# Pooled attention with a token mixer: a fourth score bank, a new order of each tile's work, and unrolled loops

## The chip, the cores and the metric

The kernel runs on one core of a Trainium2 chip. The metric is the device time of one execution in microseconds (us); lower is better. TensorE (PE) multiplies matrices and writes to PSUM, a memory of eight banks; VectorE (DVE), ScalarE (ACT) and GpSimd (POOL) work element by element, and GpSimd does not touch PSUM here. SyncE (SP) issues the loads and stores. Each engine takes its instructions in the order of its own program; between engines only semaphores set an order.

## The reference, cut to what matters

```python
q_pool = q.reshape(B, H, S // 2, 2, D).mean(axis=3)      # B=4, H=8, S=1152, D=64
scores = scale * np.matmul(q_pool, k.transpose(0, 1, 3, 2))
scores = scores - np.max(scores, axis=-1, keepdims=True)
attn = np.exp(scores)
attn = attn / (np.sum(attn, axis=-1, keepdims=True) + 1e-09)
x = np.matmul(attn, v)                                   # heads side by side: (4, 576, 512)
h = x.transpose(0, 2, 1) @ U @ V                         # a mixer over the 576 positions, rank 32
u = x + h.transpose(0, 2, 1)
out = u + np.maximum(u @ w_ch1, 0.0) @ w_ch2             # 512 -> 2048 -> 512
```

## The kernel before, in words

There are two stages, each a block of the program: attention, and then the mixer with the two-layer network (`mlp`). The change touches the attention stage; in the second one only the names of PSUM banks become views of others.

Every fp32 operand of a product is split into a rounded high part and the low rest, and the products of the parts are added up in PSUM.

The 32 heads are worked in 16 pairs, `i`. A pair has 2 x 576 = 1152 pooled queries, cut into nine tiles `t` of 128 (`NQT`); tile 4 (`MIX`) holds 64 queries of each head. Counted over all pairs, tile `g` is 9`i` + `t`, 144 in all. A head has 1152 keys, three chunks `c` of 384 (`C3`). For each tile:

- `scores` (L302, matmuls on L322): for each of three chunks two matmuls of 384 columns (four in tile 4), into the three banks of `ps_scores`. They wait until ScalarE has read the tile before out of those banks (`probs_head` for the first two, `probs_ready` for the third).
- `row_max` (VectorE, L474 and L479): one maximum for each chunk, and the negated maximum of the three.
- `softmax` (ScalarE, L418): two exponentials, over 768 and 384 keys, each with a row sum, into `probs`. The first is called the head here, the second the tail. Between tiles there are three `probs` buffers, but one set of score banks.
- `turn_probs` (L335): for each chunk three transposes of 128x128 into one of the three banks of `ps_probs`.
- `cut_probs` on ScalarE (L424) copies a turned chunk to its high part, and on VectorE (L485) takes the low rest. The next tile's `turn_probs` of the same chunk waits for the latter (`pT_lo`).
- `values` (L350): a window `w` of 288 queries takes 18 matmuls of 288 columns, done as two halves of 9, each half in one tile. There are four windows to a pair. After the second half ScalarE's `copy_out` (L434, L435) reads the bank `ps_out`.

When the four windows of a pair have been copied, GpSimd adds their two parts (`add_out`, L261), TensorE turns the sum (`turn_out` L363, `turn_last` L369) into the bank `ps_x`, and VectorE multiplies it by the inverse row sums into `X` (`normalise`, L523). VectorE also adds the row sums (L492) and inverts them (L499), in three groups to a pair, between the three maxima and the negated one.

The order of the work is written out by hand. In tile `t` of the loop the engines go through:

- TensorE: `scores` of the next tile; `turn_probs` of chunk 2 of the tile before; chunk 0 of this tile; nine value matmuls (in all tiles but `t` = 4); chunk 1 of this tile.
- ScalarE: `cut_probs` of chunks 1 and 2 of the tile before, and of chunk 0 of this one; both exponentials of the next tile; in four tiles (`t` = 1, 3, 6, 8) `copy_out`.
- VectorE: the maxima of the next tile; the three cuts in ScalarE's order; `normalise` at `t` = 5, the rest at `t` = 6.
- GpSimd, as straight code for all pairs: keys, queries and values of the next heads are split as soon as `scores_full` or `out_full` says that the old ones are no longer read.

TensorE, ScalarE and VectorE run pair 0 and pair 15 as code of their own and the 14 between in a hardware loop (`each_pair`, L158). SP issues the loads of later heads as GpSimd frees their buffers. PSUM holds `trio` (2 x 3 banks) and `solo` (2 x 1).

Of the kernel before, what the change touches and what calls it, by code (L numbers as in the profile page):

```python
# [5 lines left out]
ALU = mybir.AluOpType  # L6
# [9 lines left out]
def pooled_attention_mixer(  # L16
# [50 lines left out]
    with ExitStack() as whole:  # L67
# [10 lines left out]
        trio = [whole.enter_context(nc.psum_tensor(f"trio{n}", [P, 3, BANK], F32)) for n in range(2)]  # L78
        solo = [whole.enter_context(nc.psum_tensor(f"solo{n}", [P, BANK], F32)) for n in range(2)]
# [17 lines left out]
        with ExitStack() as ctx:  # L97
# [16 lines left out]
            row_sum = sb("row_sum", [P, 2, NQT])  # L114
            inv_sum = sb("inv_sum", [P, NQT])

            ps_scores, ps_probs = trio
            ps_out, ps_x = solo
# [21 lines left out]
            x_turned, x_last = sem("x_turned"), sem("x_last")  # L140
            x_head, x_ready = sem("x_head"), sem("x_ready")
            uv_zero, uv_in, v_ab_hi, v_ab_cut = sem("uv_zero"), sem("uv_in"), sem("v_ab_hi"), sem("v_ab_cut")
            sum_safe, inv_ready = sem("sum_safe"), sem("inv_ready")
# [14 lines left out]
            def each_pair(eng, body):  # L158
                body(0, True, False)
                with eng.Fori(1, PAIRS - 1) as i:  # L160
                    body(i, False, False)
                body(PAIRS - 1, False, True)
# [53 lines left out]
            def _(pool):  # L216
# [45 lines left out]

                nc.gpsimd.memset(o_hi[:, :], 0.0).then_inc(o_zero, 1)
                nc.gpsimd.memset(o_lo[:, :], 0.0).then_inc(o_zero, 1)

                def pair(i, first, last):
# [6 lines left out]
                    if not first:  # L273
                        pool.wait_ge(out_full, 4 * i - 2)
# [12 lines left out]
                    cut_values(1, i)  # L287

                for i in range(PAIRS):
                    pair(i, i == 0, i == PAIRS - 1)  # L290

# [6 lines left out]
                add_out(PAIRS - 1)  # L298

            @block.tensor  # L300
            def _(pe):
                def scores(i, t, first=False):  # L302

                    if t == 0:
                        pe.wait_ge(k_cut[0], i + 1)
                        pe.wait_ge(q_cut[0], i + 1)
                    if t == MIX:
                        pe.wait_ge(k_cut[1], i + 1)
                        pe.wait_ge(q_cut[1], i + 1)
                    if not first:  # L310
                        pe.wait_ge(probs_head, tiles(i, t))
# [4 lines left out]
                    for c in range(3):  # L316
                        if c == 2 and not first:
                            pe.wait_ge(probs_ready, tiles(i, t))
                        n = 0
                        for x, col in parts:  # L320
                            for part in range(2):
                                mm = pe.matmul(ps_scores[:, c, 0:C3], qT[part][:, col:col + P],  # L322
                                               kT[x][:, c * C3:(c + 1) * C3],
                                               start=(n == 0), stop=(n == 2 * len(parts) - 1))
                                n += 1
                        mm.then_inc(scores_full, 1)

                def turn_probs(i, t, c, first):

                    pe.wait_ge(probs_head if c < 2 else probs_ready, tiles(i, t) + 1)  # L330
                    if not (first and t == 0):
                        pe.wait_ge(pT_lo, 3 * tiles(i, t) - 2 + c)
                    for n in range(3):
                        kt = 3 * c + n
                        mm = pe.transpose(ps_probs[:, c, n * P:(n + 1) * P],  # L335
                                          probs[t % 3][:, kt * P:(kt + 1) * P], ident[:, :])
                    mm.then_inc(probs_turned, 1)

                def values(i, w, half, first):

                    x = w // 2
                    if half == 0:
# [3 lines left out]
                        if not (first and w == 0):  # L346
                            pe.wait_ge(out_copied, 4 * i + w)
# [8 lines left out]
                def turn_out(i, first=False):  # L356


                    pe.wait_ge(o_added, i + 1)
                    if not first:  # L360
                        pe.wait_ge(x_ready, i)
                    for n in range(XB - 1):
                        mm = pe.transpose(ps_x[:, n * P:(n + 1) * P], o_hi[:, (n + 1) * P:(n + 2) * P], ident[:, :])  # L363
                    mm.then_inc(x_turned, 1)

                def turn_last(i):

                    pe.wait_ge(x_head, i + 1)
                    pe.transpose(ps_x[:, 0:P], o_hi[:, 0:P], ident[:, :]).then_inc(x_last, 1)  # L369
# [3 lines left out]
                scores(0, 0, first=True)  # L373

                def pair(i, first, last):
                    for t in range(NQT):
                        if t < NQT - 1:
                            scores(i, t + 1)
                        elif not last:
                            scores(i + 1, 0)  # L380
                        if t > 0 or not first:
                            before = (i, t - 1) if t > 0 else (i - 1, NQT - 1)
                            turn_probs(*before, 2, first)
                        turn_probs(i, t, 0, first)
                        if t == 5 and not first:
                            turn_out(i - 1)
                        if t == 6 and not first:
                            turn_last(i - 1)
                        if t < 4 and not first:
                            values(i - 1, 2 + t // 2, t % 2, False)  # L390
                        if t > 4:
                            values(i, (t - 5) // 2, (t - 5) % 2, first)
                        turn_probs(i, t, 1, first)

                each_pair(pe, pair)
                turn_probs(PAIRS - 1, NQT - 1, 2, False)

# [3 lines left out]
                values(PAIRS - 1, 2, 0, False)  # L401
                values(PAIRS - 1, 2, 1, False)
                mix_low(pe, 0, 3)
                values(PAIRS - 1, 3, 0, False)
                values(PAIRS - 1, 3, 1, False)
                for t in range(4, NQT):
                    mix_low(pe, 0, t)
                turn_out(PAIRS - 1)
                turn_last(PAIRS - 1)

            @block.scalar
            def _(act):
                def softmax(i, t, first=False):
                    act.wait_ge(max_ready, tiles(i, t) + 1)
                    if t >= 3 or not first:
                        act.wait_ge(probs_turned, 3 * tiles(i, t) - 6)
                    for n, (lo, hi, done) in enumerate([(0, 2, probs_head), (2, 3, probs_ready)]):
                        nc.scalar.activation(probs[t % 3][:, lo * C3:hi * C3].rearrange("p (c n) -> p c n", n=C3),  # L418
                                             ps_scores[:, lo:hi, 0:C3], ACT.Exp, bias=neg_max[:, t:t + 1],
                                             accum_out=row_sum[:, n, t:t + 1]).then_inc(done, 1)  # L420

                def cut_probs(i, t, c):
                    act.wait_ge(probs_turned, 3 * tiles(i, t) + c + 1)
# [4 lines left out]
                def copy_out(i, w, first=False):  # L428
# [3 lines left out]
                    if not first:  # L432
                        act.wait_ge(x_last, i)
# [3 lines left out]

                act.wait_ge(q_added, 1)
                nc.scalar.activation(qT[0][:, q_span(0)], q_sum[:, :], ACT.Copy, scale=SCALE).then_inc(q_hi[0], 1)
                act.wait_ge(o_zero, 2)  # L440
                softmax(0, 0, True)

                def pair(i, first, last):
                    for t in range(NQT):
                        if t > 0 or not first:
                            before = (i, t - 1) if t > 0 else (i - 1, NQT - 1)
                            cut_probs(*before, 1)
                            cut_probs(*before, 2)
                        cut_probs(i, t, 0)
                        if t < NQT - 1:  # L450
                            softmax(i, t + 1, first)
                        elif not last:
                            softmax(i + 1, 0, first)
                        if t in (1, 3) and not first:
                            copy_out(i - 1, 2 + t // 2, False)
                        if t in (6, 8):
                            copy_out(i, (t - 5) // 2, first)

                each_pair(act, pair)
                for c in (1, 2):  # L460
                    cut_probs(PAIRS - 1, NQT - 1, c)
# [4 lines left out]
            def _(dve):  # L466
# [4 lines left out]
                def row_max(i, t, between=None):  # L471
                    for c in range(3):
# [3 lines left out]
                    if between is not None:  # L476
                        between()
# [23 lines left out]
                def between_max(i, t, first):  # L501


                    if t == 6:
                        add_sums(i, 0)
# [394 lines left out]
```

## Time and profile before

| | us |
|---|---|
| median of three runs | 1002.92 (1002.66 to 1002.99) |
| the profiled execution | 1001.73 |
| its span in the trace | 999.9 |
| first exponential of tile 0 begins | 13.94 |
| first exponential of tile 143 begins | 550.28 |
| the second stage's first load is issued | 569.52 |

Busy shares of the span: TensorE 95% (its weight loads 86%), VectorE 58%, ScalarE 52%, GpSimd 38%. A row of the timeline gives the start, the busy time, the engine, the line, the operation with what it writes and reads, and a count; in brackets, the idle time before it and whose event ended that. Consecutive equal instructions are merged into one row. Matmuls overlap, so that the distance between two starts, not the duration of one, is what a matmul takes up in a row of them.

### The profile page before, as it was taken

Reading aid. Unit: us, or ns where it says so; the run is one execution under the profiler, and the core shown is the slowest. Engines: PE = TensorE matmul, PEld = TensorE weight load, DVE = VectorE, ACT = ScalarE, POOL = GpSimd, SP = SyncE. Lnnn points to the kernel's source line nnn. Section 1 sums busy time; section 2 is a strip of 40 time slices with the busy share of each in tenths; the row PEclk is TensorE's granted clock in tenths of the full one; section 3 lists DMA queues with packets and bytes.
Section 4 is the critical chain, followed back from the end, with each engine's and each line's share of the span. In section 5 each row is a group of like instructions: output and inputs, shape, how many; then the busy total and the mean of one; then the engine's idle time right before and its main releaser. Section 6 shows DMA issues by size and latency. Waiting matters only on the chain. (4 is left out here: it accounts for less than half of the span.)

```text
span 999.9 us, 17197 instructions
## 1 busy us (share of the span) xinstructions
PE 953.2 (95%) x5648; PEld 856.1 (86%) x5648; DVE 579.3 (58%) x1353; ACT 521.4 (52%) x1276; POOL 383.7 (38%) x294
## 2 busy tenths in 40 slices
PE   4899999999999999999999999999999999999998
PEld 3788888888888888888888679999899999999997
DVE  5888988898889888988898362122121221221211
ACT  3788878888878888888888344111111111111110
POOL 5645865585568556855773075100000000000000
PEclk9999999999999999999999999999999999999999
DMA  8324422442244225422420180000000100100000
GB/s 201 79 56 104 118 59 71 106 108 69 59 118 106 66 64 118 101 64 71 118 58 2 51 286 1 1 32 1 1 32 1 31 0 0 32 0 0 32 1 32
DMA packets 26526, 61.28 MB, mean 61 GB/s; under 512 B 5632, under 2 KB 9728, under 8 KB 26496
## 3 DMA queue, kind: packets, MB, share of 16 engines
q1 hardware_dynamic: 26496, 60.90, 23.4%
q8 instruction: 17, 0.28, 0.1%
q14 instruction: 13, 0.11, 0.0%
HBM read 56.16 MB, written 4.72 MB: 61 GB/s over the span
## 5 line engine op out<-in xcount | busy, mean ns | idle before, releaser
L474 DVE TENSOR_REDUCE part_max<-trio 128x1 f32<-128x384 f32 x432 | 217.1, 550 | 66.6 <-PE trio L322 61.9
L424 ACT ACTIVATE pT_hi<-trio 128x384 fp32r<-128x384 f32 x432 | 192.8, 493 | 86.4 <-PE trio L335 84.9
L418 ACT ACTIVATE probs<-trio,neg_max 128x768 f32<-128x768 f32 (+1 forms) x288 | 211.5, 746 | 14.7 <-DVE neg_max L479 14.7
L485 DVE TENSOR_TENSOR pT_lo<-trio,pT_hi 128x384 fp32r<-128x384 f32 x432 | 212.8, 547 | 2.1 <-ACT pT_hi L424 2.1
L829 DVE SCALAR_TENSOR_TENSOR hT<-trio,hT 128x384 fp32r<-128x384 f32 x96 | 53.5, 558 | 274.4 <-ACT hT L773 274.4
L335 PE MATMUL trio<-ident,probs 128*128 128x128 f32 x1296 | 191.2, 275 | 20.6 <-DVE pT_lo L485 20.6
L773 ACT ACTIVATE hT<-trio 128x384 fp32r<-128x384 f32 x96 | 47.3, 492 | 306.1 <-PE trio L675 306.1
L335 PEld LDWEIGHTS trio<-ident,probs 128*128 128x128 f32 x1296 | 153.9, 141 | 36.2 <-DVE pT_lo L485 24.4
L686 PE MATMUL trio<-w_hi,hT 128*128 128x512 f32 x576 | 179.1, 392 | 0.0
L675 PE MATMUL trio<-uT_hi,w_hi 128*128 128x384 f32 x384 | 131.1, 341 | 0.0
L675 PE MATMUL trio<-uT_lo,w_hi 128*128 128x384 f32 x384 | 129.4, 337 | 0.0
L675 PE MATMUL trio<-uT_hi,w_lo 128*128 128x384 f32 x384 | 128.8, 335 | 0.0
L686 PEld LDWEIGHTS trio<-w_hi,hT 128*128 128x128 f32 x576 | 106.8, 188 | 18.1
L686 PE MATMUL trio<-w_lo,hT 128*128 128x512 f32 x288 | 113.9, 395 | 0.0
L322 PE MATMUL trio<-kTA,qT_hi 128*128 128x384 f32 x240 | 90.5, 377 | 16.4 <-DVE qT_lo L550 10.8
L261 POOL TENSOR_TENSOR o_hi<-o_hi,o_lo 128x640 f32<-128x640 f32 x16 | 24.6, 1540 | 185.9 <-ACT o_lo L435 185.9
L322 PE MATMUL trio<-kTB,qT_hi 128*128 128x384 f32 x240 | 87.6, 365 | 4.1 <-ACT probs L418 2.6
L322 PE MATMUL trio<-kTA,qT_lo 128*128 128x384 f32 x240 | 82.0, 342 | 0.0
L350 PE MATMUL solo<-pT_hi,v_partsB 128*128 128x288 f32 x288 | 81.2, 305 | 0.1
L350 PE MATMUL solo<-pT_hi,v_partsA 128*128 128x288 f32 x288 | 81.1, 304 | 0.0
L350 PE MATMUL solo<-pT_lo,v_partsA 128*128 128x288 f32 x288 | 80.9, 304 | 0.0
L322 PE MATMUL trio<-kTB,qT_lo 128*128 128x384 f32 x240 | 80.8, 337 | 0.0
(75 smaller groups left out, 1469.9 us busy)
## 6 DMA issues: line engine op xcount, KB each, us to landing
q_raw<-in_q_dram SPq DMA_DIRECT2D x64, 288.0 KB, 5.1
k_rawA<-in_k_dram SPq DMA_DIRECT2D x32, 288.0 KB, 4.3
k_rawB<-in_k_dram SPq DMA_DIRECT2D x32, 288.0 KB, 4.3
w_raw<-in_moe_w_ch_dram SPq DMA_DIRECT2D x16, 512.0 KB, 9.7
v_rawA<-in_v_dram SPq DMA_DIRECT2D x16, 288.0 KB, 2.7
v_rawB<-in_v_dram SPq DMA_DIRECT2D x16, 288.0 KB, 2.8
out_dram<-X SPq DMA_DIRECT2D x16, 256.0 KB, 2.1
out_dram<-X SPq DMA_DIRECT2D x4, 128.0 KB, 2.4
```

Source lines behind the costliest of these rows:

```text
L261: nc.gpsimd.tensor_tensor(o_hi[:, :], o_hi[:, :], o_lo[:, :], ALU.add).then_inc(o_added, 1)
L322: mm = pe.matmul(ps_scores[:, c, 0:C3], qT[part][:, col:col + P], kT[x][:, c * C3:(c + 1) * C3], start=(n == 0), stop=(n == 2 * len(parts) ...
L335: mm = pe.transpose(ps_probs[:, c, n * P:(n + 1) * P], probs[t % 3][:, kt * P:(kt + 1) * P], ident[:, :])
L350: mm = pe.matmul(ps_out[:, 0:WIN], v_parts[x][:, kt, :], pT[part][:, kt, w * WIN:(w + 1) * WIN], start=(kt == 0 and part == 0), stop=(kt = ...
L418: nc.scalar.activation(probs[t % 3][:, lo * C3:hi * C3].rearrange("p (c n) -> p c n", n=C3), ps_scores[:, lo:hi, 0:C3], ACT.Exp, bias=neg_ ...
L424: nc.scalar.activation(pT[0][:, 3 * c:3 * c + 3, t * P:(t + 1) * P], ps_probs[:, c, 0:C3].rearrange("p (n m) -> p n m", n=3), ACT.Copy).th ...
L474: nc.vector.tensor_reduce(part_max[:, t, c:c + 1], ps_scores[:, c, 0:C3], AX_X, ALU.max).then_inc(max_part, 1)
L485: nc.vector.tensor_tensor(pT[1][at], ps_probs[:, c, 0:C3].rearrange("p (n m) -> p n m", n=3), pT[0][at].bitcast(F32), ALU.subtract).then_i ...
L675: mm = pe.matmul(ps_h[:, f % 2, 0:C3], w1[a][:, dt, f * P:(f + 1) * P], uT[s][b][:, dt, :], start=(dt == 0 and n == 0), stop=(dt == ND - 1 ...
L686: mm = pe.matmul(ps_acc[:, n, :], hT[:, a, f % 2, n * P:(n + 1) * P], w2[b][:, f, :], start=(f == 0 and e == 0), stop=(f == NF - 1 and e = ...
L773: nc.scalar.activation(hT[:, 0, f % 2, :], ps_h[:, f % 2, 0:C3], ACT.Relu).then_inc(h_hi, 1)
L829: nc.vector.scalar_tensor_tensor(out=hT[:, 1, f % 2, :], in0=ps_h[:, f % 2, 0:C3], scalar=0.0, in1=hT[:, 0, f % 2, :].bitcast(F32), op0=AL ...
```

## The change

PSUM becomes two groups of four banks. The score banks are four: chunk number 0 is now the last 384 keys and alternates between banks 2 and 3 from tile to tile, and chunks 1 and 2 (the other 768 keys) have banks 0 and 1. The pair loop of TensorE, ScalarE and VectorE becomes straight code over all 144 tiles. The order of each tile's work changes on all three. The output of a pair is turned in two parts (three blocks at `t` = 4, two at `t` = 5) in bank 1 of `ps_probs`, from where ScalarE copies it into a new SBUF buffer (`stage_out`); GpSimd normalises from there and adds the row sums; the inverse is taken once for a pair on VectorE. `row_sum` is doubled. Windows of values move to other tiles. At the end of the stage VectorE adds the last pair's parts and normalises from PSUM. Its core:

```diff
-            ps_scores, ps_probs = trio
-            ps_out, ps_x = solo
+            ps_scores, ps_probs, ps_out = quad[0], quad[1][:, 0:3, :], quad[1][:, 3, :]
+            def bank(g, c):
+                return 2 + g % 2 if c == 0 else c - 1
+            def keys(c):
+                return slice(2 * C3, S) if c == 0 else slice((c - 1) * C3, c * C3)
+            TURN_ORDER = [(1, 2, 3), (4, 0)]
+            def window_at(t):
+                return {4: (0, 0, 0), 5: (0, 0, 1), 6: (0, 1, 0), 7: (0, 1, 1),
+                        8: (0, 2, 0), 0: (1, 2, 1), 1: (1, 3, 0), 2: (1, 3, 1)}.get(t)
...
             @block.tensor
+                def scores(g, c):
+                    i, t = divmod(g, NQT)
+                    if c == 0:
...
+                        if g > 1:
+                            pe.wait_ge(probs_ready, g - 1)
+                    elif g > 0:
+                        pe.wait_ge(probs_head, g)
...
+                for g in range(LAST + 1):
+                    i, t = divmod(g, NQT)
+                    turning = t - TURN_AT if i > 0 and t in (TURN_AT, TURN_AT + 1) else None
+                    if g < LAST:
+                        scores(g + 1, 0)
+                    if g > 0:
+                        turn_probs(g - 1, 2)
+                    if turning is not None:
+                        pe.wait_ge(o_added, i)
+                        pe.wait_ge(pT_lo, 3 * g - 1)
+                        turn_out(i - 1, turning, 1)
+                    if g < LAST:
+                        scores(g + 1, 1)
+                        scores(g + 1, 2)
+                    if window_at(t) is not None:
+                        late, w, half = window_at(t)
+                        if i >= late:
+                            values(i - late, w, half)
+                    turn_probs(g, 0)
+                    if turning is not None:
+                        pe.wait_ge(x_staged, 2 * i - 1 + turning)
+                    turn_probs(g, 1)
+                turn_probs(LAST, 2)
...
             @block.scalar
+                for g in range(LAST + 1):
+                    i, t = divmod(g, NQT)
+                    exp_head(g)
+                    if g > 0:
+                        cut_probs(g - 1, 2)
+                    if i > 0 and t in (TURN_AT, TURN_AT + 1):
+                        stage_out(i - 1, t - TURN_AT)
+                    if window_at(t) is not None:
+                        late, w, half = window_at(t)
+                        if half == 1 and i >= late:
+                            copy_out(i - late, w)
+                    exp_tail(g)
+                    cut_probs(g, 0)
+                    cut_probs(g, 1)
+                cut_probs(LAST, 2)
...
             @block.vector
+                for g in range(LAST + 1):
+                    i, t = divmod(g, NQT)
+                    if g > 0:
+                        cut_probs(g - 1, 0)
+                    if g < LAST:
+                        part_of_max(g + 1, 0)
+                    if g > 0:
+                        cut_probs(g - 1, 1)
+                        cut_probs(g - 1, 2)
+                    if g < LAST:
+                        part_of_max(g + 1, 1)
+                        part_of_max(g + 1, 2)
+                        row_max(g + 1)
+                    if i > 0 and t == TURN_AT:
+                        invert(i - 1)
...
             @block.gpsimd
+                    if not first:
+                        normalise(i - 1)
```

The last two lines stand behind `cut_values(1, i)`; `add_sums(i - 1)` stands behind `cut_queries(1, i)`. `exp_head` is the exponential over 768 keys (chunks 1 and 2), `exp_tail` that over 384 (chunk 0). After the last tile TensorE does the second half of window 2 and both halves of window 3, between the same `mix_low` products as before, and turns the last pair's output.

## Rows read from the trace of the kernel before

**Rows 1.** Windows: us, PE, PEld, DVE, ACT, POOL busy, PEclk, DMA share, GB/s.
```profile
13.94:48.70 34.76, 28.24 (x171) 24.80 (x171) 26.89 (x62) 24.69 (x64) 24.74 (x21) 1.00 0.44 107
...
250.90:284.63 33.73, 32.21 (x220) 29.39 (x218) 29.69 (x75) 27.76 (x71) 21.62 (x18) 1.00 0.35 88
...
550.28:569.52 19.24, 17.32 (x89) 11.95 (x87) 5.45 (x17) 6.01 (x16) 1.53 (x1) 1.00 0.00 0
```
**Rows 2.** Waits of pair 250.90 to 284.63: total us, times, longest us.
```profile
PEld trio L322 <- ACT probs L418: 2.3, 8, 0.4
```
**Rows 3.** Timeline of one tile (its period, and the value matmuls behind), three engines.
```profile
254.41 0.90 ACT L418 ACTIVATE probs<-trio,neg_max 128x768 f32<-128x768 f32 x1
255.31 0.57 ACT L418 ACTIVATE probs<-trio,neg_max 128x384 f32<-128x384 f32 x1
255.46 0.44 PE L322 MATMUL trio<-kTA,qT_hi 128*128 128x384 f32 x1
...
256.11 1.49 DVE L474 TENSOR_REDUCE part_max<-trio 128x1 f32<-128x384 f32 x3 [0.36 <-PE trio L322]
256.27 0.34 PE L322 MATMUL trio<-kTA,qT_hi 128*128 128x384 f32 x1
...
256.63 0.82 PE L335 MATMUL trio<-ident,probs 128*128 128x128 f32 x6
257.16 0.88 ACT L424 ACTIVATE pT_hi<-trio 128x384 fp32r<-128x384 f32 x2 [0.81 <-PE trio L335]
257.20 0.38 PE L350 MATMUL solo<-pT_lo,v_partsB 128*128 128x288 f32 x1
257.42 0.29 PE L350 MATMUL solo<-pT_hi,v_partsB 128*128 128x288 f32 x1
...
257.63 0.16 DVE L479 TENSOR_REDUCE neg_max<-part_max 128x1 f32<-128x3 f32 x1
257.92 0.91 ACT L418 ACTIVATE probs<-trio,neg_max 128x768 f32<-128x768 f32 x1
...
258.47 0.49 PE L335 MATMUL trio<-ident,probs 128*128 128x128 f32 x3
```
**Rows 4.** Timeline of PE: first and ninth of tile 4's twelve score matmuls.
```profile
262.53 0.44 PE L322 MATMUL trio<-kTA,qT_hi 128*128 128x384 f32 x1
...
264.03 0.33 PE L322 MATMUL trio<-kTA,qT_hi 128*128 128x384 f32 x1
```
**Rows 5.** Timeline of PE: scores that follow three transposes without a wait.
```profile
274.06 0.49 PE L335 MATMUL trio<-ident,probs 128*128 128x128 f32 x3
274.30 0.42 PE L322 MATMUL trio<-kTB,qT_hi 128*128 128x384 f32 x1
```
**Rows 6.** Timeline: a copy_out and what follows it; a copy_out released by TensorE.
```profile
259.50 0.40 ACT L434 ACTIVATE o_hi<-solo 64x288 f32<-64x288 f32 x1
...
260.34 1.25 ACT L424 ACTIVATE pT_hi<-trio 128x384 fp32r<-128x384 f32 x3
...
553.15 0.30 PE L350 MATMUL solo<-pT_lo,v_partsA 128*128 128x288 f32 x1
...
553.48 0.41 ACT L434 ACTIVATE o_hi<-solo 64x288 f32<-64x288 f32 x1 [0.50 <-PE solo L350]
```
**Rows 7.** Timeline: VectorE's cuts, and the transposes that the first of them releases.
```profile
250.71 1.47 DVE L485 TENSOR_TENSOR pT_lo<-trio,pT_hi 128x384 fp32r<-128x384 f32 x3
...
251.31 0.55 PE L335 MATMUL trio<-ident,probs 128*128 128x128 f32 x3 [0.23 <-DVE pT_lo L485]
```
**Rows 8.** Timeline of POOL: the one sum of a pair's output, and its wait.
```profile
268.49 1.54 POOL L261 TENSOR_TENSOR o_hi<-o_hi,o_lo 128x640 f32<-128x640 f32 x1 [11.11 <-ACT o_lo L435]
```
**Rows 9.** Timeline of PE: two of the first score matmuls; the stage's last turn.
```profile
11.57 0.52 PE L322 MATMUL trio<-kTA,qT_hi 128*128 128x384 f32 x1
...
11.89 0.52 PE L322 MATMUL trio<-kTA,qT_lo 128*128 128x384 f32 x1
...
568.40 0.33 PE L369 MATMUL solo<-ident,o_hi 128*128 128x128 f32 x1 [0.98 <-DVE X L523]
```

More of the change, by code:

```diff
@@ L77, in pooled_attention_mixer @@
         u_ab = under_hidden.enter_context(nc.sbuf_tensor("u_ab", [P, NQT, 2, RR], F32))
-        trio = [whole.enter_context(nc.psum_tensor(f"trio{n}", [P, 3, BANK], F32)) for n in range(2)]
-        solo = [whole.enter_context(nc.psum_tensor(f"solo{n}", [P, BANK], F32)) for n in range(2)]
+        quad = [whole.enter_context(nc.psum_tensor(f"quad{n}", [P, 4, BANK], F32)) for n in range(2)]
+        trio = [quad[n][:, 0:3, :] for n in range(2)]
+        solo = [quad[n][:, 3, :] for n in range(2)]
         def x_tile(t, g):
@@ L297, in _ @@
                 pool.wait_ge(v_ab_cut, 1)
-                add_out(PAIRS - 1)
             @block.tensor
             def _(pe):
[L302 to L311, printed above, removed]
+                def scores(g, c):
+                    i, t = divmod(g, NQT)
+                    if c == 0:
+                        if t == 0:
+                            pe.wait_ge(k_cut[0], i + 1)
+                            pe.wait_ge(q_cut[0], i + 1)
+                        if t == MIX:
+                            pe.wait_ge(k_cut[1], i + 1)
+                            pe.wait_ge(q_cut[1], i + 1)
+                        if g > 1:
+                            pe.wait_ge(probs_ready, g - 1)
+                    elif g > 0:
+                        pe.wait_ge(probs_head, g)
                     if t == MIX:
@@ L315, in scores, with turn_probs @@
                         parts = [(0 if t < MIX else 1, qcol(t))]
[L316 to L332, printed above, removed]
+                    n = 0
+                    for x, col in parts:
+                        for part in range(2):
+                            mm = pe.matmul(ps_scores[:, bank(g, c), 0:C3], qT[part][:, col:col + P],
+                                           kT[x][:, keys(c)], start=(n == 0), stop=(n == 2 * len(parts) - 1))
+                            n += 1
+                    mm.then_inc(scores_full, 1)
+                def turn_probs(g, c):
+                    pe.wait_ge(probs_head if c < 2 else probs_ready, g + 1)
+                    if g > 0:
+                        pe.wait_ge(pT_lo, 3 * g - 2 + c)
                     for n in range(3):
@@ L335, in turn_probs, with values @@
                         mm = pe.transpose(ps_probs[:, c, n * P:(n + 1) * P],
-                                          probs[t % 3][:, kt * P:(kt + 1) * P], ident[:, :])
+                                          probs[g % 3][:, kt * P:(kt + 1) * P], ident[:, :])
                     mm.then_inc(probs_turned, 1)
-                def values(i, w, half, first):
+                def values(i, w, half):
                     x = w // 2
@@ L345, in values @@
                         pe.wait_ge(pT_lo, 3 * (tiles(i, last_tile) + 1))
-                        if not (first and w == 0):
+                        if i > 0 or w > 0:
                             pe.wait_ge(out_copied, 4 * i + w)
@@ L354, in values, with turn_out @@
                         mm.then_inc(out_full, 1)
[L356 to L363, printed above, removed]
+                def turn_out(i, n, into):
+                    for m, b in enumerate(TURN_ORDER[n]):
+                        mm = pe.transpose(ps_probs[:, into, m * P:(m + 1) * P], o_hi[:, b * P:(b + 1) * P], ident[:, :])
@@ L364, in turn_out @@
                     mm.then_inc(x_turned, 1)
-                def turn_last(i):
-                    pe.wait_ge(x_head, i + 1)
-                    pe.transpose(ps_x[:, 0:P], o_hi[:, 0:P], ident[:, :]).then_inc(x_last, 1)
                 pe.wait_ge(ident_set, 1)
                 pe.wait_ge(zeros_set, 2)
[L373 to L393, printed above, removed]
@@ L395, in _ @@
-                each_pair(pe, pair)
-                turn_probs(PAIRS - 1, NQT - 1, 2, False)
+                for c in range(3):
+                    scores(0, c)
+                for g in range(LAST + 1):
[20 more added lines that the diff above has]
+                    turn_probs(g, 1)
@@ L400, in _ @@
                     mix_low(pe, 0, t)
[L401 to L402 removed]
+                values(PAIRS - 1, 2, 1)
                 mix_low(pe, 0, 3)
[L404 to L405 removed]
+                values(PAIRS - 1, 3, 0)
+                values(PAIRS - 1, 3, 1)
                 for t in range(4, NQT):
                     mix_low(pe, 0, t)
[L408 removed]
@@ L409, in _ @@
-                turn_last(PAIRS - 1)
+                pe.wait_ge(o_added, PAIRS)
+                pe.wait_ge(pT_lo, 3 * LAST + 2)
+                turn_out(PAIRS - 1, 0, 1)
+                pe.wait_ge(pT_lo, 3 * LAST + 3)
+                turn_out(PAIRS - 1, 1, 2)
             @block.scalar
             def _(act):
[L413 to L420, printed above, removed]
@@ L440, in _ @@
                 act.wait_ge(o_zero, 2)
[L441 to L461, printed above, removed]
+                for g in range(LAST + 1):
+                    i, t = divmod(g, NQT)
+                    exp_head(g)
[11 more added lines that the diff above has]
+                cut_probs(LAST, 2)
                 for w in range(2, 4):
@@ new lines, in normalise_last, with scaled @@
+                def normalise_last(i):
+                    def scaled(rows, tile, count, into, at, x):
+                        n0, n1 = rows
+                        src = ps_probs[n0:n1, into, 0:C3].rearrange("p (t x d) -> p t x d", x=2, d=D)
+                        return nc.vector.tensor_tensor(
+                            X[n0:n1, tile:tile + count, i, :], src[:, at:at + count, x, :],
+                            inv_sum[n0:n1, tile:tile + count, None].broadcast_to([n1 - n0, count, D]), ALU.mult)
+                    dve.wait_ge(inv_ready, i + 1)
+                    dve.wait_ge(x_turned, 2 * i + 1)
+                    scaled((0, P), 1, 3, 1, 0, 0)
+                    scaled((0, P), MIX + 1, 3, 1, 0, 1)
+                    dve.wait_ge(x_turned, 2 * i + 2)
+                    scaled((0, HALF), MIX, 1, 2, 0, 0)
+                    scaled((0, P), NQT - 1, 1, 2, 0, 1)
+                    scaled((HALF, P), MIX, 1, 2, 1, 1)
+                    scaled((0, P), 0, 1, 2, 1, 0).then_inc(x_ready, 1)
```

173 lines of the change are left out of this document (83 added, 90 removed).

## The prediction

> **What bounds the kernel now.** I looked first at the windows of the attention stage, one pair of heads at a time. A pair takes 33.73 us, and within it TensorE shows 32.21 us busy, its weight loads 29.39, VectorE 29.69, ScalarE 27.76, GpSimd 21.62; the clock is granted in full (1.00) [rows 1]. So four engines are close to the period and none fills it. The matmuls' busy time overlaps, so the next question was what the engines wait for. In that pair the weight loads of the scores waited eight times for the exponential [rows 2]: a chain between engines, with one turn per tile.
>
> The chain stands in one tile's timeline [rows 3]. The head's exponential starts at 254.41; TensorE's scores start 1.05 us later, at 255.46; the first maximum 0.65 us after that; three maxima take 1.49; the negated maximum starts 0.03 later and takes 0.16; the next head starts at 257.92, 0.13 later. The sum is 3.51, and so is the distance of the two heads. This chain, not TensorE, sets the tile now. From the first head (13.94) to the last (550.28) it takes 536.3 us [rows 1].
>
> **The change, part by part.** *What it takes from this chain.* A third of the scores and one maximum of 0.50 go ahead of the head. By the new VectorE order, head to head would be: head 0.90, ScalarE's cut of chunk 2 0.49, handoff 0.03, VectorE's cut 0.49, two maxima 0.99, 0.19 and 0.13, in all 3.2 us. Taken alone this is a gain of 0.3 a tile.
>
> *The loop that it makes.* Follow the new programs from one head to the next. TensorE may write scores 1 and 2 of tile g+1 only after head g, which reads their banks. Behind them in its program stand nine value matmuls, and behind those the transposes of chunks 0 and 1 of tile g. ScalarE's program has the cuts of these two chunks in front of head g+1. So the values, which no engine waits for in most tiles, now lie between two heads. Before, that cut of chunk 1 came after the next head. Counted from the head's start, from rows 3:
> - scores start at +1.05 (254.41 to 255.46);
> - four score matmuls take 0.81 (255.46 to the fifth, 256.27);
> - nine values at 0.13 (257.42 to 258.47 are eight) take 1.18;
> - from the first transpose to ScalarE's first cut 0.53 (256.63 to 257.16), two cuts until the next exponential 0.76 (257.16 to 257.92).
>
> The sum is **4.33 us** for a tile with values, against 3.51. VectorE's 3.2 is hidden beneath it, and so are the two score matmuls and three transposes that stand first in a tile: they run while ScalarE does its cuts and the next head, and TensorE then waits about 1 us.
>
> *The four tiles with a copy (`t` = 0, 2, 5, 7).* ScalarE's `copy_out` now belongs to the very half window that TensorE issues in this tile, and stands ahead of the tail's exponential and both cuts. The ninth value starts at 1.05 + 0.81 + 1.05 = 2.91 and lasts 0.29; the copy follows 0.03 after the end (553.45 to 553.48), and takes 0.84 until the next instruction [rows 6]; the tail takes 0.57 [rows 3], the two cuts 0.76. That is **5.40 us**.
>
> *The tile without values (`t` = 3).* Its scores are those of tile 4, twice as many: eight take 1.50 [rows 4]. 1.05 + 1.50 + 0.53 + 0.76 = 3.84.
>
> *The two tiles that turn the output.* The turn goes into bank 1 of the probabilities, so it waits for VectorE's cut of chunk 1 of the tile before. From the head: ScalarE's first cut starts at -0.76 and ends 0.49 later; handoff 0.03; VectorE's cut, the early maximum and the second cut take 0.49 + 0.50 + 0.55, and the transposes follow 0.05 after (251.26 to 251.31) [rows 7]: +1.35, which is later than the head's release. Scores start 0.24 behind three transposes [rows 5], 0.16 behind two. At `t` = 4: 1.35 + 0.24 + 0.81 + 1.18 + 1.29 = 4.87. At `t` = 5, with a copy: 1.35 + 0.16 + 0.81 + 1.05 + 0.32 + 0.84 + 0.57 + 0.76 = 5.86. ScalarE's two `stage_out` fall in its wait for the values and cost nothing; without that cover they would cost about a cut each, 0.4.
>
> *Sum of a pair.* Three copies 16.20, `t` = 5 5.86, three plain tiles 12.99, `t` = 3 3.84, `t` = 4 4.87: **43.76 against 33.73, +10.0**. Fifteen pairs give +150.5. Pair 0 has no late windows and nothing to turn: three tiles near the old time, then 3.84, three of 4.33 and two of 5.40, about +4.
>
> *What costs nothing.* GpSimd takes on the normalising and the sums. Its sum over 640 columns takes 1.54 and had waited 11.11 for its input [rows 8]; the new operations have some 700 columns a pair, about 2 us, within that wait. Behind them are only the next heads' keys, due eight tiles later. SP's loads follow the same semaphores in the same order. VectorE loses the sums, all but one inverse, and the normalising, which had delayed maxima in some tiles; it was no longer to be the bound. The straight code I price at zero: pair 0 is already code outside the loop, and ran with the same full clock [rows 1]; for the upper end I allow 1% of the stage, 7 us.
>
> *The end.* From the last head to the second stage 19.24 us pass [rows 1]. Half a window (1.2) moves into the loop, the wait of 0.98 between the last two turns goes [rows 9], the parts are added on VectorE: about -3.
>
> *Total.* 150.5 + 4 - 3 = +151.5. The profiled execution took 1001.73, of which 999.9 is the span; this gives 1153.2. The median of the three runs is 1.2 above the profiled one, hence **1154 us**.
>
> *The unknowns.* The trace does not show values behind scores. Behind transposes the first value costs 0.22 instead of 0.13 (257.20 to 257.42); I take none of that (the operands are of the kind that went before), and keep 0.09 x 8 x 16 = 11 us for the upper end. From below: the handoffs around ScalarE's cuts may overlap more than in rows 3; 0.2 in each of 144 tiles is -29.
>
> **The rivals.**
>
> *Faster: nothing lies between the heads that was not there before.* If the transposes of chunks 0 and 1 reached ScalarE without the values ahead of them, the loop would be 1.05 + 0.81 + 1.29 = 3.15, VectorE's chain 3.2 would come next, and TensorE's own stream would bound. It comes to 0.57 + 1.27 + 0.24 + 1.17 = 3.25 for six transposes, nine values, three transposes and six scores [rows 3, 5], about 30.4 a pair with tile 4's extra scores, the turns and one more change of kind a tile. That is -3.3 x 16 - 3, or **946 us**. For it: the maxima do leave the chain, and VectorE loses work. Against it: the order of both programs as written. It decides at the point where TensorE would start the values before the head is done; they stand behind two score products that wait for that head.
>
> *No change: TensorE bounds already.* It shows 96% busy within the pair [rows 1], and the change leaves its matmuls as they are: **1003 us**. Against it: it waited for the exponential in eight of nine tiles [rows 2], and the chain explains the whole 3.51. The Trainium skill, Perfetto Trace Analysis, section Identifying the Most-Contended Engine, says to judge TensorE by the busy share of its weight loads and to improve the most contended engine first. By that rule the 29.39 us of weight loads in a pair would be the measure, and a better interleaving could only bring the time nearer to it, not raise it. The trace does not bear that out as a forecast for this change: the period is a sum of handoffs over three engines.
>
> *Much slower: the clock falls.* TensorE would idle for about 1 us in every tile. At the lower of its two levels (1.2 GHz) scores follow at 0.32 (11.57 to 11.89) [rows 9], at the higher (2.4 GHz) at 0.19 (1.50 for eight) [rows 4]. A tile's 0.81 + 1.18 + 0.53 on TensorE would grow by some 70%, +1.8, so up to 144 x 1.8 = 260 us: **1410 us** if all of the stage ran so. Against it: in the window of pair 0, nine tiles mostly without values, it was busy for 28.24 of 34.76 and the clock was granted at 1.00 [rows 1]. The new loop has TensorE wait about a quarter of the time in plain tiles and more in copies, so less busy than there.
>
> **How the numbers follow.** The forecast is a reading of program order, and each of its waits follows from the change's own semaphores: 0.89. The clock 0.05, faster 0.04, no change 0.02. The range 1120 to 1190 takes the lower end of the handoffs (-29) and, above, 11 for the values, 7 for the straight code and about 15 for waits that a hand count leaves out. Differences under 0.2% (2 us) are about what a measurement cannot tell from no change. Faster 0.04, within 0.2% 0.02, slower 0.94.
>
> **What would show it.** Heads 4.3 us apart in plain tiles, 5.4 in tiles with a copy; ScalarE's waits for TensorE's transposes and for `ps_out` at the top of its list; TensorE waiting for the head in every tile; weight loads busy for two thirds of a pair instead of 87%; VectorE waiting for scores. I am wrong if the tiles with a copy are no longer than the others (then the copy did not wait), if heads are nearer than 3.5 us, or if PEclk falls below 1.00.

## The result and the profile after

| | us |
|---|---|
| before, median of four runs | 1002.79 (1002.54 to 1002.99) |
| changed, median of four runs | 1162.95 (1160.77 to 1163.62) |
| ratio, changed to before | 1.1593, 95% interval 1.1573 to 1.1614 |
| forecast | 1154, range 1120 to 1190 |
| profiled execution and its span | 1163.59 and 1161.8 |

The changed kernel is 16% slower, where 15% was forecast; the time lies 9 us above the forecast and inside its range. The page of its profile begins:

```profile
span 1161.8 us, 15777 instructions
...
PE 970.0 (83%) x5648; PEld 865.3 (74%) x5648; DVE 565.6 (49%) x1200; ACT 530.6 (46%) x1306; POOL 413.7 (36%) x385
```

More work is not the cause: TensorE ran the same 5648 matmuls, VectorE 153 instructions fewer. ScalarE has 30 more (`stage_out`) and GpSimd 91 more (sums and normalising, 30 us of busy time over the whole span), and yet the shares of all five rows fell, because the span grew. One pair of heads in the windows, and then its waits, answer to [rows 1] and [rows 2]:

```profile
320.77:364.78 44.01, 32.83 (x220) 29.49 (x218) 28.69 (x65) 28.36 (x74) 23.71 (x24) 1.00 0.27 68
```

```profile
ACT pT_hi L470 <- PE quad L378: 7.2, 5, 1.7
ACT o_hi L480 <- PE quad L393: 7.1, 4, 1.9
PEld quad L366 <- ACT probs L456: 6.5, 7, 1.1
...
PE quad L366 <- ACT probs L456: 4.8, 7, 0.8
PE quad L366 <- ACT probs L463: 4.0, 4, 1.0
```

A pair takes 44.01 us against 33.73 with the same 29.5 us of weight loads. ScalarE waits for TensorE (transposes and values, 14.3 us in a pair) and TensorE for ScalarE (the head, L456, and the tail, L463). Engines that wait for each other in turn are a loop. This is one plain tile (`t` = 6) of TensorE and ScalarE, of which [rows 3] were the parts:

```profile
306.67 0.91 ACT L456 ACTIVATE probs<-quad,neg_max 128x768 f32<-128x768 f32 x1
...
307.72 0.44 PE L366 MATMUL quad<-kTB,qT_hi 128*128 128x384 f32 x1 [0.69 <-ACT probs L456]
...
308.53 0.30 PE L393 MATMUL quad<-pT_hi,v_partsA 128*128 128x288 f32 x1
308.66 0.29 PE L393 MATMUL quad<-pT_lo,v_partsA 128*128 128x288 f32 x1
...
309.73 0.81 PE L378 MATMUL quad<-ident,probs 128*128 128x128 f32 x6
310.26 0.87 ACT L470 ACTIVATE pT_hi<-quad 128x384 fp32r<-128x384 f32 x2 [1.65 <-PE quad L378]
...
311.01 0.90 ACT L456 ACTIVATE probs<-quad,neg_max 128x768 f32<-128x768 f32 x1
```

From the head the scores start after 1.05, the values 0.81 later, the transposes 1.20 later, the first cut 0.53 later and the next head 0.75 later: 4.34, where the sum said 4.33. The tile behind it (`t` = 7) has a copy, shown here by ScalarE alone:

```profile
311.89 0.50 ACT L470 ACTIVATE pT_hi<-quad 128x384 fp32r<-128x384 f32 x1
314.28 0.40 ACT L480 ACTIVATE o_hi<-quad 64x288 f32<-64x288 f32 x1 [1.89 <-PE quad L393]
314.70 0.41 ACT L481 ACTIVATE o_lo<-quad 64x288 f32<-64x288 f32 x1
315.13 0.58 ACT L463 ACTIVATE probs<-quad,neg_max 128x384 f32<-128x384 f32 x1
...
315.70 0.86 ACT L470 ACTIVATE pT_hi<-quad 128x384 fp32r<-128x384 f32 x2
316.44 0.91 ACT L456 ACTIVATE probs<-quad,neg_max 128x768 f32<-128x768 f32 x1
```

ScalarE stands still for 1.89 us at the head of a list in which a tail and two cuts wait behind the copy: 311.01 to 316.44 is 5.43, forecast 5.40.

The distances from head to head, by tile, are the measure in all that follows (a head here is the first exponential of a tile). They are read off ScalarE's timeline, in one pair of each run without a tile at the lower clock:

| us | t=0 | 1 | 2 | 3 | 4 | 5 | 6 | 7 | 8 | pair |
|---|---|---|---|---|---|---|---|---|---|---|
| before | 3.51 | 3.51 | 3.55 | 4.54 | 3.56 | 3.50 | 4.04 | 3.50 | 4.02 | 33.73 |
| forecast | 5.40 | 4.33 | 5.40 | 3.84 | 4.87 | 5.86 | 4.33 | 5.40 | 4.33 | 43.76 |
| changed | 5.42 | 4.36 | 5.43 | 3.86 | 4.92 | 5.90 | 4.36 | 5.43 | 4.33 | 44.01 |
| e1, values ahead | 3.60 | 3.38 | 3.61 | 3.84 | 3.75 | 4.34 | 3.37 | 3.62 | 3.43 | 32.94 |
| e2, before, values behind | 4.87 | 4.67 | 5.05 | 5.74 | 3.56 | 4.68 | 4.69 | 4.90 | 4.71 | 42.87 |
| e3, copy a tile later | 4.32 | 4.93 | 4.35 | 3.83 | 4.94 | 4.83 | 4.77 | 4.35 | 4.76 | 41.08 |
| e4, one value of nine | 4.34 | 3.28 | 4.34 | 3.86 | 3.88 | 4.84 | 3.27 | 4.36 | 3.29 | 35.46 |
| e5, e1 and tail first | 3.56 | 3.16 | 3.56 | 3.85 | 3.74 | 3.79 | 3.14 | 3.41 | 3.13 | 31.34 |
| e6, e5 and cut first | 3.57 | 3.15 | 3.56 | 3.86 | 3.54 | 3.67 | 3.14 | 3.40 | 3.14 | 31.03 |
| e7, first halves twice | 5.41 | 5.56 | 5.42 | 3.85 | 6.12 | 5.91 | 5.56 | 5.43 | 5.52 | 48.78 |
| e8, tail first | 4.86 | 4.36 | 4.87 | 3.83 | 4.93 | 5.35 | 4.35 | 4.87 | 4.33 | 41.75 |

### The profile page after: what moved, and what is told of

The parts are those of the page before. It is cut to its first block and busy times, and to the rows that moved or that the text cites. A ratio compares the mean times of both kernels' runs of the same rounds, so it can differ in the third digit from the quotient of the medians.

```text
span 1161.8 us, 15777 instructions
## 1 busy us (share of the span) xinstructions
PE 970.0 (83%) x5648; PEld 865.3 (74%) x5648; DVE 565.6 (49%) x1200; ACT 530.6 (46%) x1306; POOL 413.7 (36%) x385
## 5 line engine op out<-in xcount | busy, mean ns | idle before, releaser
L536 DVE TENSOR_TENSOR pT_lo<-quad,pT_hi 128x384 fp32r<-128x384 f32 x432 | 237.9, 554 | 225.5 <-ACT pT_hi L470 223.3
L470 ACT ACTIVATE pT_hi<-quad 128x384 fp32r<-128x384 f32 x432 | 197.7, 493 | 122.9 <-PE quad L378 122.8
L523 DVE TENSOR_REDUCE part_max<-quad 128x1 f32<-128x384 f32 x432 | 227.4, 550 | 18.5 <-PE quad L366 12.7
L378 PE MATMUL quad<-ident,probs 128*128 128x128 f32 x1296 | 190.1, 274 | 1.1 <-ACT probs L463 1.0
L705 PE MATMUL quad<-w_hi,hT 128*128 128x512 f32 x576 | 179.1, 392 | 0.0
L378 PEld LDWEIGHTS quad<-ident,probs 128*128 128x128 f32 x1296 | 159.7, 141 | 7.6 <-ACT probs L463 1.6
L456 ACT ACTIVATE probs<-quad,neg_max 128x768 f32<-128x768 f32 x144 | 130.6, 907 | 4.1 <-DVE neg_max L529 4.1
L694 PE MATMUL quad<-uT_hi,w_hi 128*128 128x384 f32 x384 | 131.0, 341 | 0.0
L694 PE MATMUL quad<-uT_lo,w_hi 128*128 128x384 f32 x384 | 129.4, 337 | 0.0
L694 PE MATMUL quad<-uT_hi,w_lo 128*128 128x384 f32 x384 | 128.8, 335 | 0.0
L463 ACT ACTIVATE probs<-quad,neg_max 128x384 f32<-128x384 f32 x144 | 85.4, 593 | 1.5
```

What stands on the lines that cost most here:

```text
L378: mm = pe.transpose(ps_probs[:, c, n * P:(n + 1) * P], probs[g % 3][:, kt * P:(kt + 1) * P], ident[:, :])
L456: nc.scalar.activation(probs[g % 3][:, 0:2 * C3].rearrange("p (c n) -> p c n", n=C3), ps_scores[:, 0:2, 0:C3], ACT.Exp, bias=neg_max[:, t: ...
L463: nc.scalar.activation(probs[g % 3][:, 2 * C3:S], ps_scores[:, bank(g, 0), 0:C3], ACT.Exp, bias=neg_max[:, t:t + 1], accum_out=row_sum[:, ...
L470: nc.scalar.activation(pT[0][:, 3 * c:3 * c + 3, t * P:(t + 1) * P], ps_probs[:, c, 0:C3].rearrange("p (n m) -> p n m", n=3), ACT.Copy).th ...
L523: nc.vector.tensor_reduce(part_max[:, g % NQT, c:c + 1], ps_scores[:, bank(g, c), 0:C3], AX_X, ALU.max).then_inc(max_part, 1)
L536: nc.vector.tensor_tensor(pT[1][at], ps_probs[:, c, 0:C3].rearrange("p (n m) -> p n m", n=3), pT[0][at].bitcast(F32), ALU.subtract).then_i ...
```

## The experiments

The theory: the time goes into what stands between two heads, in TensorE's list (the values) and in ScalarE's (the copy ahead of tail and cuts). Rival 1: other parts of the change cost it. Rival 2: TensorE's clock.

**e1: the values ahead of the scores that wait.**

```diff
                     if g > 0:
                         turn_probs(g - 1, 2)
+                    if window_at(t) is not None:
+                        late, w, half = window_at(t)
+                        if i >= late:
+                            values(i - late, w, half)
                     if turning is not None:
...
                         scores(g + 1, 2)
-                    if window_at(t) is not None:
-                        late, w, half = window_at(t)
-                        if i >= late:
-                            values(i - late, w, half)
                     turn_probs(g, 0)
```

> The changed kernel, with the nine value matmuls of a tile put ahead of the scores that wait for the head (and ahead of the turn), everything else as it is. Theory (the values lie between two heads): they now run while the head does, the plain tile falls from 4.35 to about TensorE's own stream, 3.3 us, tiles with a copy to some 3.6 to 3.8, a pair from 44.0 to 33 or 34, and the time to 985 to 1005 us. Rival 1 (the other parts of the change, the banks, the early scores, the turn through SBUF or the straight code, cost the time): it stays over 1100. Rival 2 (TensorE's clock): the tiles keep their 4.3 us and only the five tiles at the lower clock, 7.6 us in all, could go.

Measured: **985.6 us** (984.9 to 986.54), ratio to before 0.9831 (0.9808 to 0.9853). Its windows and its waits for the head in one pair:

```profile
112.23:145.17 32.94, 31.13 (x221) 28.99 (x219) 28.73 (x65) 28.22 (x74) 23.84 (x24) 1.00 0.37 91
```

```profile
PEld quad L366 <- ACT probs L456: 0.5, 1, 0.5
PE quad L366 <- ACT probs L456: 0.3, 1, 0.3
```

Four lines moved take 177 us off. All other parts of the change are still in, and with them the kernel is 1.7% faster than before; so they are not what costs the 160 us. TensorE now does the values while it would wait for the head.

**e2: the same move in the kernel before.**

```diff
                             scores(i + 1, 0)
+                        if t < 4 and not first:
+                            values(i - 1, 2 + t // 2, t % 2, False)
+                        if t > 4:
+                            values(i, (t - 5) // 2, (t - 5) % 2, first)
                         if t > 0 or not first:
...
-                        if t < 4 and not first:
-                            values(i - 1, 2 + t // 2, t % 2, False)
-                        if t > 4:
-                            values(i, (t - 5) // 2, (t - 5) % 2, first)
                         turn_probs(i, t, 1, first)
```

> The kernel before, with only its nine value matmuls moved: from between the transposes of chunks 0 and 1 to directly behind the scores of the next tile. Theory: a loop head, six scores 1.17, nine values 1.18, six transposes and two cuts 1.29, with 1.05 ahead, 4.69 us in each tile with values against 3.51; a pair about 43, the time about 1145. The copies stand behind the exponentials here, so no tile pays for them. Rival 1 (the other parts of the change): the time stays within 10 us of 1003. Rival 2 (the clock): no more than about 10 us, with PEclk below 1.00.

Measured: 1141.68 us, in one run, against 1001.84 for before on the same chip. None of the new banks, orders or straight code is in it, and its mean granted clock is 1.00. Four tiles with values (`t` = 1, 5, 6, 8) take 4.67 to 4.71, expected 4.69; the tile without values (`t` = 4) 3.56, as before. One point of the expectation missed: tiles 0, 2 and 7 take 4.87 to 5.05, because a first half of values now waits for the copy of the window before it (0.9 us in three waits). In one pair:

```profile
ACT pT_hi L424 <- PE trio L335: 15.1, 8, 3.1
PEld trio L322 <- ACT probs L418: 10.3, 9, 1.4
...
PEld solo L350 <- ACT o_lo L435: 0.9, 3, 0.4
```

The same two engines wait for each other. e1 and e2 together settle the place: moving the values alone makes either kernel slow or fast.

**e3: the copy one tile later.**

```diff
-                    if window_at(t) is not None:
-                        late, w, half = window_at(t)
+                    if t > 0 and window_at(t - 1) is not None:
+                        late, w, half = window_at(t - 1)
                         if half == 1 and i >= late:
                             copy_out(i - late, w)
```

> The changed kernel, with ScalarE's copy of a finished window put into the next tile's list, at the same place (behind the cut of chunk 2). Theory: tiles with a copy fall from 5.42 to 4.35 (and from 5.90 to 4.8), while the first half of the next window waits for its copy, +0.3 in three tiles; a pair 40.6, the time 1163 - 15 x 3.4 - 2 = about 1110. Rival 1: no change, the copy's wait is covered by something else that is as late, 1160. Rival 2 (the clock): only the five slow tiles can move, 1155 to 1163.

Measured: 1114.74 us (one run). The tiles that had a copy fall to 4.32 to 4.35, the one that also turns to 4.83. The next window's first half paid more than expected, 4.76 to 4.93 where 4.65 was expected: the copy now runs without a wait of ScalarE, and the cuts behind the values come later than in a plain tile by 0.41 to 0.58:

```profile
138.53 0.50 ACT L470 ACTIVATE pT_hi<-quad 128x384 fp32r<-128x384 f32 x1
139.06 0.40 ACT L480 ACTIVATE o_hi<-quad 64x288 f32<-64x288 f32 x1
139.47 0.41 ACT L481 ACTIVATE o_lo<-quad 64x288 f32<-64x288 f32 x1
...
141.82 0.87 ACT L470 ACTIVATE pT_hi<-quad 128x384 fp32r<-128x384 f32 x2 [1.25 <-PE quad L378]
```

So the copy's place costs about 1.07 a copy, and can be had back in part by moving it.

**e4: one value matmul in each half instead of nine.**

```diff
-                    for kt, part in products[half * NKT:(half + 1) * NKT]:
+                    for kt, part in [products[0], products[-1]][half:half + 1]:
```

> The changed kernel with one value matmul in each half window instead of nine; the product of probabilities and values is left out but for these. Theory: eight matmuls of 0.13 us leave each loop, plain tiles 4.35 - 1.05 = 3.3, tiles with a copy 5.42 - 1.05 = 4.4, a pair 35.6, the end of the stage 3 us shorter, in all 1163 - 15 x 8.4 - 5 - 3 = about 1029, or 1022 without the five slow tiles. Rival 1 (the values run beside other work): less than 30 us goes. Rival 2 (the clock): with less for TensorE to do between its waits, more tiles at the lower clock, PEclk well under 0.99 in the stage.

Measured: 1033.93 us (one run). Plain tiles 3.27 to 3.29, tiles with a copy 4.34 to 4.36: 1.04 to 1.09 less each, the whole time of the eight matmuls. Thirteen tiles ran at the lower clock (below), where the changed kernel had five; they are 0.8 to 1.2 us longer, 13 in all, and this is the miss against 1022.

**e7: the first half's nine matmuls twice.**

```diff
                     products = [(kt, part) for kt in range(NKT) for part in range(2)]
+                    if half == 0:
+                        for kt, part in products[:NKT]:
+                            pe.matmul(ps_out[:, 0:WIN], v_parts[x][:, kt, :],
+                                      pT[part][:, kt, w * WIN:(w + 1) * WIN],
+                                      start=(kt == 0 and part == 0), stop=(kt == NKT // 2 and part == 0))
```

> The changed kernel with the nine matmuls of each window's first half issued twice (the second pass starts the sum again, so the result stays). Theory: each second pass stands between two heads and costs nine times 0.131, 1.18 us, in tiles 1, 4, 6 and 8 of every pair: 63 times in the tiles and once in the end, +75, 1238 us; the tiles with a copy stay at 5.42. Rival 1 (values run beside other work in tiles without a copy): less than +20. Rival 2 (the clock): with more for TensorE to do the tiles at the lower clock go, 7.6 us less, 1231.

Measured: 1242.7 us (one run), 80 above the changed kernel. Tiles 1, 4, 6 and 8 take 1.19 to 1.20 more, the others nothing. With e4 this makes a straight line: each value matmul between two heads costs its 0.13 us in full, in both directions. The tiles at the lower clock did not go; there are seven, against the second rival.

**e8: the tail ahead of stage_out and copy_out, nothing else.**

```diff
                         cut_probs(g - 1, 2)
+                    exp_tail(g)
                     if i > 0 and t in (TURN_AT, TURN_AT + 1):
...
-                    exp_tail(g)
                     cut_probs(g, 0)
```

> The changed kernel, values where it has them, with only ScalarE's order changed: the tail's exponential ahead of stage_out and copy_out. Theory: the tail (0.57) then runs while ScalarE would wait for the values, and only copy and cuts stay behind that wait; tiles with a copy 5.42 to 4.85, and 5.90 to 5.3; a pair 2.3 less, 1163 - 15 x 2.3 - 1 = about 1127. The plain tiles stay at 4.35. Rival (the wait for the values costs ScalarE nothing): 1155 to 1163.

Measured: 1121.51 us (one run). The tiles with a copy fall to 4.86 and 4.87, with the turn to 5.35; no tile ran at the lower clock, and the 7.6 us that this saves are more than the 5.5 missing to 1127. ScalarE's wait for the values was time in which it could do the tail, here in the tile that also turns (`t` = 5):

```profile
158.90 0.60 ACT L463 ACTIVATE probs<-quad,neg_max 128x384 f32<-128x384 f32 x1
...
161.40 0.41 ACT L480 ACTIVATE o_hi<-quad 64x288 f32<-64x288 f32 x1 [1.45 <-PE quad L393]
```

**e5 and e6: a version that beats both.** e5 is e1 with the diff of e8. e6 is e5 with, on VectorE:

```diff
+                    turning = i > 0 and t in (TURN_AT, TURN_AT + 1)
+                    if turning:
+                        cut_probs(g - 1, 1)
                     if g < LAST:
                         part_of_max(g + 1, 0)
                     if g > 0:
-                        cut_probs(g - 1, 1)
+                        if not turning:
+                            cut_probs(g - 1, 1)
                         cut_probs(g - 1, 2)
```

> The changed kernel with the values ahead of the scores that wait for the head, and on ScalarE the tail's exponential ahead of stage_out and copy_out. Theory (what stands in a list between two heads, or ahead of what TensorE waits for, is paid in the tile): the tail no longer waits for the copy, TensorE's early scores of the tile after next no longer wait for the tail, and the tiles with a copy and their successors (3.60 and 3.38 to 3.43 with the values ahead alone) lose about 0.3 to 0.4 a copy; a pair from 32.96 to 31.3, the time from 985.6 to about 960. Rival (TensorE's own stream of 3.3 us is already the bound everywhere): 980 to 986.

> As e5_ahead_tail_first, and in the two tiles that turn the output VectorE cuts chunk 1 of the tile before ahead of the early maximum. Theory: the turn waits for that cut; it comes 0.5 us sooner, and the two tiles (3.75 and 4.34 with the values ahead alone) lose 0.2 to 0.4 each, 5 to 10 us in all, about 952. Rival: with the values ahead, TensorE reaches the turn only after the cut is done, so that nothing changes against e5.

Measured: e5 **959.8 us** (958.47 to 960.05), ratio to before 0.9576 (0.956 to 0.9592); e6 **956.21 us** (955.42 to 956.9), 0.9537 (0.952 to 0.9553). e5 came out at its number. e6 gained 3.6 us where 5 to 10 were expected: 0.20 in `t` = 4 and 0.12 in `t` = 5. In e5 the turn of tile 4 starts 1.40 after the head (121.72 behind 120.32), in e6 1.23 (122.09 behind 120.86), and there it stands 0.13 behind the last value, so that no more could be had from the earlier cut. In e6 a pair looks like this:

```profile
106.72:137.75 31.03, 30.23 (x222) 28.99 (x219) 28.24 (x65) 27.86 (x74) 23.82 (x24) 1.00 0.40 96
```

TensorE is now busy for 30.23 of 31.03 us, near its own stream of about 30.4 of the prediction. The Trainium skill, Perfetto Trace Analysis, section Identifying the Most-Contended Engine, would take the weight loads as TensorE's measure of headroom. They are 29.0 to 29.6 us a pair in all kernels with the same matmuls, 67% of the pair in the changed one and 93% in e6. Read as a floor, this measure of the Trainium skill agrees with these runs, since no pair is shorter; as a forecast of a reordering it says nothing, because the changed kernel went away from the floor.

## Why the prediction was right, point by point

*The chain before.* That one turn per tile through head, scores, maxima and negated maximum set the time rests on the trace, where the steps add up to the distance; no run changed that chain alone. e1 fits it: with the chain shortened by one maximum and the values hidden, the time falls. By how much was the faster rival's question. It had said 946 for a kernel whose values are not between the heads; e1 gave 985.6, because the copies still stood ahead of tails and the turn still waited, and e6, with both moved, 956. Its two bounds were a little too long: plain tiles of e5 and e6 take 3.13 to 3.16, less than the 3.2 of VectorE's chain and the 3.25 of TensorE's own stream.

*The loop that it makes.* 4.33 forecast, 4.33 to 4.36 measured; e2, e4 and e7 show it by itself. The changed kernel holds a control of its own: tiles 1 and 2 of pair 0 have no values yet and take 3.18 and 3.14, where the faster rival's loop without values was 3.15. The first value behind scores took 0.13 (308.53 to 308.66), not 0.22, so the lower of the two bounds was the right one to take.

*The copy.* 5.40 forecast, 5.42 measured; e3 and e8 take it apart.

*The turn.* 4.87 and 5.86 forecast, 4.92 and 5.90 measured. The turn started 1.40 and 1.41 after the head, not 1.35; at `t` = 5:

```profile
300.77 0.90 ACT L456 ACTIVATE probs<-quad,neg_max 128x768 f32<-128x768 f32 x1
...
302.18 0.41 PE L402 MATMUL quad<-ident,o_hi 128*128 128x128 f32 x2 [1.18 <-DVE pT_lo L536]
```

*What was to cost nothing.* GpSimd's normalising took 1.81 for its four instructions and the two sums 0.20 each (about 2 estimated for all), and it still waits 10.5 us a pair for the copies. The straight code's price of zero fits: the tiles of all pairs but the five below come out at the sums.

*The end.* From the last head (715.32) to the end of the span 446.5 us, before 449.6: -3.1, forecast -3.

*The total.* Pairs 1 to 14 are 10.24 longer than before without their four slow tiles, 143.3; pair 15 10.3; pair 0 3.9 without its slow tile; five slow tiles 7.6; the end -3.1. That is +162.0, and the spans differ by 161.9. Against the forecast of +151.5 the missing 10.4 are the slow tiles, 7.6, and 0.2 a pair of small handoffs, 3.1. The sum was made with the clock at its higher level throughout; its price of nothing for the clock was the one term that was wrong, by 7.6 us of the 260 that the rival would have cost.

*The signs.* Two of them did not come out as stated. The prediction called itself wrong if PEclk fell below 1.00, and it did, to 0.993 in the mean, by five tiles of 144. So the clock rival was in part right, at 3% of its price. And VectorE was to wait for scores. It does so less than before (0.7 us in a pair against 3.6 in the pair of [rows 1]); it waits for ScalarE's cuts, which follow the transposes behind the values. In the pair shown first:

```profile
DVE pT_lo L536 <- ACT pT_hi L470: 14.9, 17, 2.3
...
DVE part_max L523 <- PE quad L366: 0.7, 3, 0.3
```

This does not touch the sum, in which VectorE's chain is hidden. TensorE waited for the head in seven tiles of nine; the two that turn wait for VectorE's cut, as the sum had it.

## What to carry to other kernels

When work is moved in an engine's list, read off what then lies between one turn of the kernel's loop and the next: a filler that nobody waits for is free only where its engine would wait anyway, and costs its full time right behind the instruction that had been waited for. The same holds for an instruction that waits: whatever stands behind it in its list waits too, so the work that is ready goes ahead of it. Busy shares do not show either; the distance of two equal events of the loop, added up from handoffs, does, and here it held to 1%.

## What the runs showed that was not expected

The clock fell in five tiles of the changed kernel, one in pair 0 and then one in every fourth pair, each 5.86 to 5.88 us instead of 4.35. This is the first of those in pair 1 (window from head to head, then TensorE and ScalarE in it):

```profile
59.22:65.09 5.87, 5.17 (x28) 4.86 (x26) 3.29 (x8) 2.69 (x8) 0.00 (x0) 0.71 0.03 9
```

```profile
58.63 0.44 PE L366 MATMUL quad<-kTA,qT_hi 128*128 128x384 f32 x1 [0.95 <-ACT probs L463]
...
60.27 0.54 PE L366 MATMUL quad<-kTA,qT_hi 128*128 128x384 f32 x1 [0.70 <-ACT probs L456]
60.61 0.52 PE L366 MATMUL quad<-kTA,qT_lo 128*128 128x384 f32 x1
60.93 0.52 PE L366 MATMUL quad<-kTA,qT_hi 128*128 128x384 f32 x1
...
61.57 0.44 PE L393 MATMUL quad<-pT_hi,v_partsB 128*128 128x288 f32 x1
61.81 0.44 PE L393 MATMUL quad<-pT_lo,v_partsB 128*128 128x288 f32 x1
...
64.33 0.87 ACT L470 ACTIVATE pT_hi<-quad 128x384 fp32r<-128x384 f32 x2 [3.18 <-PE quad L378]
```

Scores follow at 0.32 instead of 0.17 and values at 0.24 instead of 0.13: the lower level, 1.2 GHz (the granted clock is 0.71 over this tile), while TensorE's list lay in the loop, so that all of it was paid. All of these tiles stand behind a tile with a copy, in which TensorE had waited twice in a row, here 0.95 for the tail and 0.70 for the head, with two scores and three transposes between. No tile of e3, e8 and e2, in which TensorE does not wait for the tail, was at the lower clock; e4 had thirteen and e7 seven. But four tiles of every pair have these two waits in the changed kernel, and five in all fell; no run changed the waits alone. What sets off the five, one in every fourth pair, from their like in the others stays open.
